# A fused attention and two-layer feed-forward kernel: weight splits placed elsewhere, first feed-forward tile one step earlier

**Profile.** One profiled execution on the slowest core, in us unless ns is written; L12 is line 12 of the kernel. 1 busy time (PEld: TensorE's weight loads), 2 busy tenths in 40 slices (PEclk: granted clock), 3 DMA queues, 4 the chain that ended last, 5 costly groups with the idle time before them and its releaser, 6 DMA issues.

```text
span 924.1 us, 14320 instructions
## 1 busy us (share of the span) xinstructions
PE 884.6 (96%) x5440; PEld 741.9 (80%) x5440; DVE 407.1 (44%) x1104; ACT 352.1 (38%) x772; POOL 104.5 (11%) x83
## 2 busy tenths in 40 slices
PE   6778879999999999999999999999999999999997
PEld 2445557777777778778899999999999999999996
DVE  5667787676766665355524321121122112112112
ACT  4556576556665553344534221121121112112111
POOL 1000000000000000115436110010010001001000
PEclk9889899999999999999999999999999999999999
DMA  5132111111111000400324000000000000000000
GB/s 182 42 122 81 52 41 40 40 38 32 42 41 41 15 15 14 138 1 1 103 54 118 1 35 1 1 34 0 0 1 33 0 0 34 0 0 34 0 0 34
DMA packets 36803, 33.73 MB, mean 36 GB/s; under 512 B 5776, under 2 KB 27280, under 8 KB 36752
## 3 DMA queue, kind: packets, MB, share of 16 engines
q1 hardware_dynamic: 36752, 33.06, 11.8%
HBM read 28.33 MB, written 4.72 MB: 36 GB/s over the span
## 4 chain that ended last, share of the span: by engine, by line
PE 89%; DVE 6%; ACT 2%; issue 2%; DMA 1%; SPq 0%; POOL 0%; DVEq 0%; ACTq 0%
PE m_bk L1059 8%; PE s_bk L1082 6%; PE tt_bk L1182 5%; PE s_bk L1184 5%; PE s_bk L1182 5%; PE s_bk L1183 5%; PE tt_bk L1184 5%; PE tt_bk L1183 5%; PE tt_bk L996 5%; PE o_bk L1082 5%; PE m_bk L1199 4%; PE m_bk L1198 4%; PE m_bk L1197 4%; PE s_bk L948 3%; PE o_bk L1004 3%; PE s_bk L1059 2%
## 5 line engine op out<-in xcount | busy, mean ns | idle before, releaser
L885 DVE TENSOR_TENSOR gv<-gv,s_bk 128x384 f32<-128x384 f32 x71 | 39.4, 554 | 281.5 <-PE s_bk L1184 281.5
L478 ACT ACTIVATE p_nat<-p_nat,negmax 128x512 f32<-128x512 f32 (+2 forms) x144 | 83.0, 578 | 79.7 <-DVE negmax L705 79.7
L547 ACT ACTIVATE gv<-tt_bk 128x384 f32<-128x384 f32 x70 | 34.4, 492 | 198.7 <-PE tt_bk L1184 198.7
L554 ACT CAST gv_hi<-gv 128x384 fp32r<-128x384 f32 x72 | 36.9, 513 | 156.6 <-PE m_bk L1199 135.9
L1182 PE MATMUL s_bk<-x_hi,w_hi 128*128 128x384 f32 x288 | 96.4, 335 | 0.0
L1183 PE MATMUL s_bk<-x_lo,w_hi 128*128 128x384 f32 x288 | 96.3, 334 | 0.0
L1184 PE MATMUL s_bk<-x_hi,w_lo 128*128 128x384 f32 x288 | 96.3, 334 | 0.0
L1182 PE MATMUL tt_bk<-x_hi,w_hi 128*128 128x384 f32 x280 | 94.9, 339 | 0.1
L1184 PE MATMUL tt_bk<-x_hi,w_lo 128*128 128x384 f32 x280 | 94.5, 338 | 0.0
L1183 PE MATMUL tt_bk<-x_lo,w_hi 128*128 128x384 f32 x280 | 94.1, 336 | 0.0
L888 DVE TENSOR_TENSOR gv_lo<-gv,gv_hi 128x384 fp32r<-128x384 f32 x72 | 51.9, 720 | 46.4 <-ACT gv_hi L554 46.4
(11 more groups left out here) (142 smaller groups left out, 1763.0 us busy)
## 6 DMA issues: line engine op xcount, KB each, us to landing
qkT<-in_q SPq DMA_DIRECT2D x16, 288.0 KB, 2.8
qkT<-in_k SPq DMA_DIRECT2D x16, 288.0 KB, 3.2
out<-o_sb SPq DMA_DIRECT2D x18, 256.0 KB, 2.0
v_raw<-in_v SPq DMA_DIRECT2D x16, 256.0 KB, 2.7
w_raw<-in_moe_w_gate SPq DMA_DIRECT2D x12, 256.0 KB, 4.7
w_raw<-in_moe_w_val SPq DMA_DIRECT2D x12, 256.0 KB, 5.0
w_raw<-in_moe_w_out SPq DMA_DIRECT2D x12, 256.0 KB, 5.6
xT<-in_moe_w_in SPq DMA_DIRECT2D x1, 2048.0 KB, 9.1
```

What stands on the lines that cost most here:

```text
L478: nc.scalar.activation(p_tile(g, tile), p_tile(g, tile), ACT.Exp, bias=negmax[:, n:n + 1], scale=-1.0, accum_out=den[:, n:n + 1]).then_inc ...
```

**Old kernel.**

| | before |
|---|---|
| median of 3 runs | 925.82 us (925.45 to 927.73) |
| profiled execution | 925.89 us, span 924.1 us |
| PE busy | 884.6 us (96%) |
| DVE busy | 407.1 us (44%) |
| ACT busy | 352.1 us (38%) |
| POOL busy | 104.5 us (11%) |
| chain that ended last | PE 89%, DVE 6%, ACT 2%, issue 2%, DMA 1% |

**Computes.**

```python
# attention: B, H, S, D = 4, 8, 576, 64
scores = scale * np.matmul(q, k.transpose(0, 1, 3, 2))       # causal mask, then softmax -> a
local = np.matmul(a, v)
mem_out = (phi(q) @ M_prev) / (phi(q) @ z_prev + 1e-06)      # phi = elu + 1
x = g * mem_out + (1 - g) * local                            # -> 2304 tokens x 512
# first feed-forward layer: 512 -> 1024 -> 512
h = x @ w_in
e = np.exp(h - h_max)
sm = e / (np.sum(e, axis=-1, keepdims=True) + 1e-09)
solu = h * sm
ln = (solu - mu) / np.sqrt(var + 1e-06) * g_ln
x = ln @ w_out
# second feed-forward layer: 512 -> 1536 -> 512
gate = 1.0 / (1.0 + np.exp(-(x @ w_gate)))
out = (gate * (x @ w_val)) @ w_out2
```

**Change tried.** M0 is 5, so steps 5 to 16 carry the tiles 0 to 11, and the tiles 12 to 17 follow the last pair. The high parts of the weights are made in the middle and at the end of steps, the low parts behind the memory scaling and behind phi, by tables of their own, all in the steps 1 to 5. The high part of x of a tile whose batch is complete only in that step (tiles 0 and 4: OWN) is made in that step, behind the copies of x; before, it was made at the end of the step ahead. Since the number of tiles in the tail is now even, the two hoisted gate and value blocks swap their banks, with one wait more.

```diff
@@ -77,7 +77,7 @@
 
 
 
-    M0 = HP + 2
+    M0 = HP + 1
     LAST = PAIRS - 1
     T_END = PAIRS - M0
 
@@ -197,12 +197,12 @@
 
         def gate_bank(n):
             if isinstance(n, int) and n < HOISTED:
-                return (m_bk[:, 0, 0:CH], s_bk[:, 0, 0:CH])[n]
+                return (s_bk[:, 0, 0:CH], m_bk[:, 0, 0:CH])[n]
             return t_bk[n % 2][:, 0:CH]
 
         def val_bank(n):
             if isinstance(n, int) and n < HOISTED:
-                return (m_bk[:, 1, 0:CH], s_bk[:, 1, 0:CH])[n]
+                return (s_bk[:, 1, 0:CH], m_bk[:, 1, 0:CH])[n]
             return s_bk[:, n % 2, 0:CH]
 
         def out_bank(m):
@@ -306,8 +306,14 @@
             return xT[:, f // 2:f // 2 + 1, a:a + DM]
 
 
-        W1_AT = {1: (0, 1), 2: (2, 3)}
-        W2_AT = {4: (0,), 5: (1, 2), 6: (3, 4, 5, 6, 7)}
+
+        W1_HI_MID, W1_HI_END = {1: (0,)}, {1: (1, 2), 2: (3,)}
+        W1_LO_MEM, W1_LO_PHI = {2: (1,), 3: (3,)}, {1: (0,), 2: (2,)}
+        W2_HI_MID, W2_HI_END = {4: (0, 1)}, {4: (2, 3, 4), 5: (5, 6, 7)}
+        W2_LO_MEM, W2_LO_PHI = {5: (2, 3, 4)}, {4: (0, 1), 5: (5, 6, 7)}
+
+
+        OWN = [t for t in range(PAIRS + 1 - M0) if HP * (((t + 1) * P - 1) // S + 1) > t + M0 - 2]
 
         def x_done(t):
 
@@ -449,9 +455,8 @@
                 if i + 3 < TILES:
                     split_x(i + 3)
                 rstd(i + 2)
-                if i > T_END + 1:
-                    split_x2_block(0, i - T_END - 2)
-                    split_w3(i - T_END - 2)
+                split_x2_block(0, i - T_END - 1)
+                split_w3(i - T_END - 1)
             for f in range(EARLY, FB2):
                 split_w3(f)
             with pool.Fori(1, CHUNKS) as c:
@@ -564,6 +569,10 @@
                     keep_both(g - 2)
                 for n in range(2, 6):
                     exp_tile(g, n)
+                for c in W1_HI_MID.get(g, ()):
+                    split_w1(c)
+                for f in W2_HI_MID.get(g, ()):
+                    split_w2(f)
                 if g:
                     keep_pt(g - 1, 0)
                     keep_pt(g - 1, 2)
@@ -576,9 +585,9 @@
                 feature_relu(g + 1)
                 exp_tile(g, 8)
                 feature_exp(g + 1)
-                for c in W1_AT.get(g, ()):
+                for c in W1_HI_END.get(g, ()):
                     split_w1(c)
-                for f in W2_AT.get(g, ()):
+                for f in W2_HI_END.get(g, ()):
                     split_w2(f)
 
             def step(g, t):
@@ -588,6 +597,8 @@
                 if t:
                     moe_ln(t - 1)
                 keep_both(g - 2)
+                if t in OWN:
+                    moe_x(t, x_done(t))
                 if g < PAIRS:
                     for n in range(2, 8):
                         exp_tile(g, n)
@@ -602,9 +613,10 @@
                 keep_pt(g - 1, 6)
                 if g < PAIRS:
                     exp_tile(g, 8)
-                for f in W2_AT.get(g, ()):
+                for f in W2_HI_END.get(g, ()):
                     split_w2(f)
-                moe_x(t + 1, x_done(t + 1))
+                if t + 1 not in OWN:
+                    moe_x(t + 1, x_done(t + 1))
                 if g < LAST:
                     feature_exp(g + 1)
                 if t:
@@ -617,7 +629,6 @@
             feature_exp(0)
             for g in range(M0):
                 early_step(g)
-            moe_x(0, x_done(0))
             for g in range(M0, PAIRS + 1):
                 step(g, g - M0)
 
@@ -644,7 +655,7 @@
                     gate(0, i + 2 - TILES)
                     keep_gv_hi(0, i + 2 - TILES)
                 moe_y(i, True)
-                f = i - t - 2
+                f = i - t - 1
                 if 0 <= f < EARLY:
                     split_x2_block(0, f)
                     split_w3(f)
@@ -821,18 +832,22 @@
                 if g:
                     scale_memory(g - 1, 0)
                     scale_memory(g - 1, 1)
+                    for c in W1_LO_MEM.get(g, ()):
+                        split_w1(c)
+                    for f in W2_LO_MEM.get(g, ()):
+                        split_w2(f)
                     keep_pt(g - 1, 1)
                 unit_max(g, 4)
                 unit_max(g, 5)
                 if g:
                     keep_pt(g - 1, 3)
                 feature(g)
+                for c in W1_LO_PHI.get(g, ()):
+                    split_w1(c)
+                for f in W2_LO_PHI.get(g, ()):
+                    split_w2(f)
                 unit_max(g, 6)
                 normalize(g, 0)
-                for c in W1_AT.get(g, ()):
-                    split_w1(c)
-                for f in W2_AT.get(g, ()):
-                    split_w2(f)
 
             def step(g, t):
                 if g < PAIRS:
@@ -1218,6 +1235,7 @@
             gate_val(0, HOISTED)
             pe.wait_ge(yt_ok, TILES - 1)
             moe_out_t(TILES - 1)
+            pe.wait_ge(gv_ok, HOISTED)
             for f in range(HOISTED):
                 out_block(0, f)
```

**After the run.** The edit saved 1.7% of the run time.

The changed kernel takes 910.24 us (median of 4 runs, 908.74 to 911.13) against 925.95 us (925.45 to 927.73): a ratio of 0.9825, 95% interval 0.9807 to 0.9844, or 15.7 us less. 915.0 us was forecast, so the time is 5 us under the forecast and at the low end of its range of 910 to 921 us. The profiled execution took 908.74 us with a span of 907.0 us; the rows of before come from a span of 924.1 us, so the two profiles lie 17.1 us apart.

The account below looks back on a forecast made before the run. TensorE was taken to bound the steps with a feed-forward tile, the others being bound elsewhere. The terms -6.9 - 5 + 1 - 1.3 + 1.3 gave -10.9 us, so 914.9; predicted 915.0 us, range 910 to 921.

Parts of the forecast that it names:

- The splits ahead of the next scores: Third and fourth steps: low parts moved into waits for TensorE take back 5 of the 11.4 us of excess.
- The clock: Third, fourth and sixth steps: granted clock read as 0.68, 0.91 and 0.82 against 1.00 in the fifth.
- The removed step against a full step and a tile: One more full step (+24.2) replaces the sixth step (-18.6) and one tile at the end (-12.5): -6.9 us.
- The fifth step's extra high and low parts: Fifth step, now with five high parts and two low parts, loses 1 us.
- x in the tile's own step and three more low parts there: First tiled step: tile 0's x passes ScalarE and GpSimd before the hidden matmuls, plus three more low parts: +1 us.
- Tile 4: Tile 4's x, made in its own step, must also pass ScalarE and GpSimd before the hidden matmuls: +0.3 us.
- Five low parts cut to three ahead of the next step: Where five low parts took 3.39 us ahead of the next step, three remain: -1.3 us.
- The way to a slower kernel: Splits cost as before, only 3 us won; x waits slow the first tile's 24 hidden matmuls: 931 us; chance of slower 0.05.

**Why the prediction had the direction right and the size too small.**

The change makes the kernel 15.7 us faster (ratio 0.9825), where the forecast's sum gave 10.9 us. Steps are numbered from 0, so the third and fourth steps are steps 2 and 3; each step takes one pair of heads through attention. A split makes of a weight a high part, on ScalarE, and a low part, on VectorE. The main cause is the place of the weight splits: with them moved alone, and the first feed-forward tile left in its old step, the kernel took 909.75 us against 925.54 us. The tile one step earlier gave 1.3 us by the medians of two kernels run side by side (910.41 and 911.68 us), and alone, with the splits left at the ends of steps, it took the kernel from 925.54 to 924.33 us. Point by point:

- **The splits ahead of the next scores: mechanism right, size wrong. This is the step that failed.** The forecast saw that VectorE stood at the end of a step for ScalarE's high part and then made low parts before it turned to the next pair's scores. It took back "5 of the 11.4 us of excess of the third and fourth steps", against the 14.69 us of the fifth, "not all", because "the work stays and ScalarE still makes most high parts at step ends". All 11.4 us came back: the two steps went from 21.38 and 19.41 us to 14.70 and 14.69. Neither reason for caution held. The work stays, but a low part of 1.22 us lies where VectorE had waits of 1.14 and 1.08 us for TensorE, and costs nothing there. ScalarE's high parts at the ends of steps cost nothing either: with the first weight's put back to their old places, and only the low parts a step later, the kernel took 910.23 us and the two steps 14.78 and 14.70 us. With high and low parts of the first weight both put back it took 919.31 us, and the two steps 19.94 and 20.17 us.
- **The clock: seen, and not counted.** The forecast named the granted clocks of 0.68, 0.91 and 0.82 but gave them no term. With extra matmuls put into TensorE's waits of these three steps, and the splits where they had been, their clock stayed at 1.00 and the old kernel got 2.9 us faster by median; the three steps lost 5.6 of their 15.3 us of excess. The waits behind the splits cost twice, once as waits and once as slow matmuls.
- **The removed step against a full step and a tile: -6.9 us, counted right in sum, and more of it due to the splits than was seen.** 24.18 - 18.58 - 12.54 uses a sixth step of 18.58 us, which the forecast called slow "partly" through a split ahead of it. Once the splits are moved that step costs 14.70 us, as every other clean one, and the exchange is worth 3.1 us; the other 3.9 us belong to the splits. The total was not hurt by it, as the forecast had said that its sum held part of what the splits cost.
- **The fifth step's extra high and low parts: +1, in fact +0.25** (14.69 to 14.94 us).
- **x in the tile's own step and three more low parts there: +1, in fact +0.9 against the first tiled step of before** (20.55 to 21.42 us). **Tile 4: +0.3, in fact +0.5** (a full step of 24.19 us became 24.65). The wait for x is 1.28 us at tile 0 and 0.24 us at tile 4; with x made in two parts, so that only the new pair is made in the step, both went and the kernel took 907.74 us.
- **Five low parts cut to three ahead of the next step: -1.3, measured -1.3** (26.42 to 25.10 us).
- **The way to a slower kernel did not come about**: PE waited for x in the first tiled step, but its clock stayed at 1.00.

With the steps' own lengths the sum is -6.7 (step 2) - 4.7 (step 3) + 0.8 (step 1) + 0.25 - 6.9 + 0.9 - 1.3 + 0.5 = -17.2 us, and the two profiled spans lie 17.1 us apart. The 0.8 us of step 1 are not shown to come from the change: that step took 15.02 us at a clock of 1.00 in the profile of the kernel before and 15.83 us at 0.89 in that of the kernel after, but 15.01 us at 1.00 in the changed kernel with x made in two parts, and 16.20 us at 0.89 in the kernel before with its later waits filled. The medians are 15.7 us apart, since the profiled execution of the changed kernel was its fastest. A second profile of it, taken from an execution of 910.41 us, shows what slower ones have: step 3 took 15.88 us with a clock of 0.89. Putting 11.4 us in the place of 5 would have given 908.5 us.

**What to carry to other kernels.**

Read a step's excess against the cleanest step of the same kind, and, where the work can go into waits of its own engine, do not take back a part of that excess without a reason: here all of it came back. What counted was not how long the side job was but whether the next pair's scores stood behind it. A step with a granted clock under 1.00 had two costs here, the wait and the slow matmuls behind it, and matmuls thrown away in the wait told them apart. Before crediting a moved tile with the length of the step that it replaces, take that step's length as it will be after the other edits.

**What the runs showed of the hardware.**

- Throw-away matmuls made the kernel faster (925.54 to 922.67 us). Step 2 of the kernel before, with waits for VectorE of 1.74, 0.62 and 1.28 us, had a granted clock of 0.68 of full speed on average, and of 0.50 (1.2 GHz) from 41.00 to 48.00 us; the memory product right behind the first of these waits already took 2.48 us where it takes 1.39 us at 1.00. With two 128x512 matmuls put ahead of its second scores and one ahead of its third it had 1.00 (2.4 GHz).
- The clock differs from one execution to the next: the same step 3 of the same kernel took 14.69 us at a clock of 1.00 and 15.88 us at 0.89. The changed kernel's runs spread over 2.4 us. With the waits filled and matmuls on zeros at the start they still spread over 2.7 us, at a median of 904.10 us, and the slowest of these (906.00 us) again had the lowest mean clock, 0.993 against 0.999 in the fastest.
- In the first 15 us the windows give a clock of 1.00, yet eight 64x512 matmuls took 1.99 us where they take 1.09 later. After 3.84 us of matmuls on zeros the same eight took 1.09 us. So at the start the row of the clock is not to be trusted here; the durations are.
